# Attention rebuilt key-major in an attention and mixture-of-experts kernel

### What does this kernel compute?

```python
mask = q_bucket[:, :, :, None] == k_bucket[:, :, None, :]
scores = scale * np.matmul(q, k.transpose(0, 1, 3, 2))
scores = np.where(mask, scores, -1000000000.0)
scores = scores - np.max(scores, axis=-1, keepdims=True)
attn = np.exp(scores)
attn = attn / (np.sum(attn, axis=-1, keepdims=True) + 1e-09)
attn_out = np.matmul(attn, v)
...
x = attn_out.transpose(0, 2, 1, 3).reshape(1536, 512)
h = x @ w_in                                   # 512 -> 2048
g = np.where(h >= 1, h, np.where(h <= -1, 0.0, (h + 1) ** 2 / 4.0))
x = g @ w_out                                  # 2048 -> 512
# then a router takes the top 2 of 8 experts (512 -> 1024 -> 512, relu)
# for each token and mixes them by softmax weights
```

### What was edited?

Scores are made twice. A first product of high parts alone (two matmuls, 76 rows) is query-major and serves only the row maximum. The maximum, negated, is transposed to a row and put into the high operand as a further contraction row. The second product is key-major (128 keys x 768 queries, in two halves of 384, four fp32r matmuls), and its exponential is directly what the values need, so the probabilities are not transposed. The values are the stationary operand (64 columns), once for each half of the queries: the first half goes to output partitions 0 to 63, the second to 64 to 127, 385 f32 columns each. Row sums are made by GpSimd, which adds up the probability tiles, and by a matmul with ones for each head and half. The hash bits come by two matmuls of 384 f32 columns in place of six of 12 columns, and the masks need no transpose. The output is feature-major, so the transposes ahead of the dense layers go. The reciprocal is now of 128 x 384 elements a head, in two pieces. A head's maximum is taken one head ahead of its key-major scores, its operands two heads ahead, and there are three operand buffers in place of two.

```diff
--- before.py
+++ after.py
...
+        a2 = mem("op_a2", OP, F32R)
+        b2 = mem("op_b2", OP, F32R)
+        a0 = mem("op_a0", OP, F32R)
+        b0 = mem("op_b0", OP, F32R)
+        Pr = mem("probs_T", [P, 3, 2, HC + 1], F32)
+        acc = mem("probs_sum", [P, 2, HC], F32)
...
+        ST_BANKS = 3
+        ps_pv = (ps_s[:, 3 * BANK:], ps_p)
+
+        def st_half(i):
+            return ps_s[:, (i % ST_BANKS) * BANK:(i % ST_BANKS) * BANK + HC]
...
+            def copy_mask(n):
+                sp.wait_ge(s_masks_made, n + 1)
+                sp.dma_start(A[n % 3][D:K_MAX, 1].bitcast(F32),
+                             A[n % 3][K_MAX:K_MAX + NF2, 0].bitcast(F32)).then_inc(s_mask_dup, 16)
+
+            def copy_k(n):
+                sp.wait_ge(s_hi_made, 2 * n + 1)
+                sp.dma_start(A[n % 3][0:D, 1].bitcast(F32), Bo[n % 3][D:2 * D, 1].bitcast(F32)).then_inc(s_k_dup, 16)
+
+            def copy_q(n):
+                sp.wait_ge(s_hi_made, 2 * n + 2)
+                sp.dma_start(Bo[n % 3][0:D, 0].bitcast(F32), A[n % 3][0:D, 0].bitcast(F32)).then_inc(q_dup[n % 2], 16)
+
...
+            for p in range(-2, HEADS):
+                if p >= -1 and exists(p + 1):
+                    load_v(p + 1)
+                if exists(p):
+                    first_raw(p)
+                if exists(p + 3):
+                    load_raw(p + 3)
+                if exists(p + 2):
+                    copy_mask(p + 2)
+                    copy_k(p + 2)
+                    copy_q(p + 2)
...
+            pool.memset(a0[:].bitcast(F32), 0.0)
+            pool.memset(a1[:].bitcast(F32), 0.0)
+            pool.memset(a2[:].bitcast(F32), 0.0)
+            pool.memset(Pr[:, :, :, HC:], GUARD / S).then_inc(s_opz_made, 1)
...
+            def add_probs(n, t):
+
+                pool.wait_ge(s_exp_done, 2 * (QT * n + t + 1))
+                g = QT * n + t
+                if t == 1:
+                    wait(pool, s_sum_done, n)
+                    pool.tensor_tensor(acc[:], Pr[:, (g - 1) % 3, :, 0:HC], Pr[:, g % 3, :, 0:HC],
+                                       ALU.add).then_inc(s_acc_made, 1)
+                else:
+                    pool.wait_ge(s_acc_made, 5 * n + t - 1)
+                    pool.tensor_tensor(acc[:], acc[:], Pr[:, g % 3, :, 0:HC], ALU.add).then_inc(s_acc_made, 1)
+
+            for n in range(HEADS):
+                first_hi(n)
+                if n > 0:
+                    add_probs(n - 1, QT - 1)
+                add_probs(n, 1)
+                first_lo(n)
+                for t in range(2, QT - 1):
+                    add_probs(n, t)
+            add_probs(HEADS - 1, QT - 1)
...
+            def exp(g):
+
+                if g >= 3:
+                    act.wait_ge(s_pv_done, g - 2)
+                    act.wait_ge(s_acc_made, acc_read(g - 3))
+                for x in range(2):
+                    act.wait_ge(s_st_done, 2 * g + x + 1)
+                    act.activation(Pr[:, g % 3, x, 0:HC], st_half(2 * g + x), ACT.Exp, scale=SCALE).then_inc(s_exp_done, 1)
+
+            def mean_copy(n):
+                act.wait_ge(s_pv_done, QT * (n + 1))
+                act.copy(vm[:, n % 2:n % 2 + 1], ps_pv[n % 2][:, HC:HC + 1]).then_inc(s_vm_made, 1)
+
+            def sum_copy(n):
+
+                act.wait_ge(s_sum_done, n + 1)
+                wait(act, s_o_done, 2 * n)
+                act.activation(L[:], ps_o[:, 0:HC], ACT.Identity, bias=guard[:, 0:1]).then_inc(s_l_made, 1)
...
+            def row_max(n, t):
+                dve.wait_ge(s_mx_done, QT * n + t + 1)
+                dve.reduce_max(m_[:, n % 2, t:t + 1], ps_h[:, 0:S], AX_X).then_inc(s_max_made, 1)
+
+            def row_shift(n, x):
+
+                js = slice(HALF * x, HALF * (x + 1))
+                dve.wait_ge(s_max_made, QT * n + HALF * (x + 1))
+                dve.tensor_scalar(nm[:, n % 2, js], m_[:, n % 2, js], NO_MATCH, -1.0, ALU.max, ALU.mult).then_inc(s_nm_made, 1)
+
+            def rinv(n, x):
+                dve.wait_ge(s_l_made, n + 1)
+                cols = slice(HC // 2 * x, HC // 2 * (x + 1))
+                dve.reciprocal(L[:, cols], L[:, cols]).then_inc(s_rinv_made, 1)
+
+            def head_out(n, x):
+
+                rows = slice(D * x, D * (x + 1))
+                dve.wait_ge(s_rinv_made, 2 * (n + 1))
+                dve.wait_ge(s_vm_made, n + 1)
+                dve.scalar_tensor_tensor(out=xt_of(n, x), in0=ps_pv[n % 2][rows, 0:HC].rearrange("p (j t) -> p j t", j=HALF),
+                                         scalar=vm[rows, n % 2:n % 2 + 1],
+                                         in1=L[rows, :].rearrange("p (j t) -> p j t", j=HALF),
+                                         op0=ALU.add, op1=ALU.mult).then_inc(s_o_done, 1)
...
+            def row_T(n, x):
+
+                pe.wait_ge(s_nm_made, 2 * n + x + 1)
+                if x == 1:
+                    pe.wait_ge(s_row_made, 2 * n + 1)
+                elif exists(n + 1):
+                    pe.wait_ge(s_masks_made, n + 2)
+                else:
+                    pe.wait_ge(s_l_made, n - 1)
                 for j in range(HALF):
+                    ins = pe.transpose(ps_o[0:1, j * P:(j + 1) * P], nm[:, n % 2, HALF * x + j:HALF * x + j + 1], ident[:])
+                ins.then_inc(s_nm_T, 1)
+
...
+            def row_sums(n):
+
+                pe.wait_ge(s_acc_made, 5 * (n + 1))
+                if exists(n + 3):
+                    pe.wait_ge(s_tb_copied, 2 * (n + 3) + 1)
+                elif exists(n + 1):
+                    pe.wait_ge(s_row_made, 2 * (n + 2))
+                else:
+                    pe.wait_ge(s_l_made, n)
+                for x in range(2):
+                    ins = pe.matmul(ps_o[D * x:D * (x + 1), 0:HC], ones64[:], acc[:, x, :], start=True, stop=True)
+                ins.then_inc(s_sum_done, 1)
+
...
+            def max_scores(n, t):
 
                 if t == 0:
+                    pe.wait_ge(s_hi_made, 2 * (n + 1))
+                    pe.wait_ge(s_k_dup, 16 * (n + 1))
+                    pe.wait_ge(s_mask_dup, 16 * (n + 1))
+                wait(pe, s_max_made, QT * n + t)
+                for lo, w in ((0, BANK), (BANK, SB_B)):
+                    keys = A[n % 3][0:K_MAX, 1, lo // P:(lo + w) // P, :].rearrange("p j t -> p (j t)")
+                    ins = pe.matmul(ps_h[:, lo:lo + w], A[n % 3][0:K_MAX, 0, t, :], keys, start=True, stop=True)
+                ins.then_inc(s_mx_done, 1)
+
+            def scores_T(n, t):
 
                 if t == 0:
+                    pe.wait_ge(s_lo_made, 2 * (n + 1))
+                    pe.wait_ge(q_dup[n % 2], 16 * (n // 2 + 1))
+                for x in range(2):
+                    i = 2 * (QT * n + t) + x
+                    if t == 0:
+                        pe.wait_ge(s_row_made, 2 * n + x + 1)
+                    if i >= ST_BANKS:
+                        pe.wait_ge(s_exp_done, i - ST_BANKS + 1)
+                    pe.matmul(st_half(i), A[n % 3][0:ROW + 1, 1, t, :], q_cols(n, x)[0:ROW + 1, :], start=True, stop=False)
+                    queries = Bo[n % 3][:, 0, HALF * x:HALF * (x + 1), :].rearrange("p j t -> p (j t)")
+                    pe.matmul(st_half(i), Bo[n % 3][:, 1, t, :], queries, start=False, stop=True).then_inc(s_st_done, 1)
+
+            def values(g):
+
+                n, t = g // QT, g % QT
+                pe.wait_ge(s_exp_done, 2 * (g + 1))
                 if t == 0:
+                    pe.wait_ge(v_in[n % 2], 16 * (n // 2 + 1))
+                    wait(pe, s_o_done, 2 * (n - 1))
+                for x in range(2):
+                    ins = pe.matmul(ps_pv[n % 2][D * x:D * (x + 1), 0:HC + 1], V[:, n % 2, t, :], Pr[:, g % 3, x, :],
+                                    start=(t == 0), stop=(t == QT - 1))
                 ins.then_inc(s_pv_done, 1)
 
             pe.wait_ge(s_projz_made, 3)
+            pe.wait_ge(s_opz_made, 6)
+            for p in range(-2, HEADS):
+                for t in range(QT):
+                    if exists(p + 1) and t < QT - 1:
+                        max_scores(p + 1, t)
+                    if t == 0 and p > 0:
+                        values(QT * p - 1)
+                    if exists(p):
+                        scores_T(p, t)
+                        if t > 0:
+                            values(QT * p + t - 1)
+                    if t in (0, 2) and exists(p + 2):
+                        raw_T(p + 2, t // 2)
+                    if t == 1 and exists(p - 1):
+                        row_sums(p - 1)
+                    if t == 3 and exists(p + 2):
+                        bits(p + 2)
+                    if t == 4 and exists(p + 1):
+                        max_scores(p + 1, QT - 1)
+                        row_T(p + 1, 0)
+                    if t == 5 and exists(p + 1):
+                        row_T(p + 1, 1)
+            values(QT * HEADS - 1)
...
-            for kc in range(KC):
-                x_T(0, kc)
-            pe.wait_ge(s_o_done, HEADS)
```

(167 more changed lines are left out.)

375 lines of the change are left out of this document (168 added, 207 removed).

### What did one profiled run look like?

The page is one execution under the profiler, slowest core; times in us unless marked ns, Lnnn a source line. Parts: engine busy times, 40 slices in busy tenths (PEclk is TensorE's granted clock), DMA queues, the critical chain, the costliest instruction groups (busy, mean ns, idle before and its releaser), DMA issues.

```text
span 1040.0 us, 16595 instructions
## 1 busy us (share of the span) xinstructions
PE 948.7 (91%) x5500; PEld 820.4 (79%) x5501; DVE 460.6 (44%) x958; ACT 386.2 (37%) x678; POOL 318.8 (31%) x213
## 2 busy tenths in 40 slices
PE   6999999999999899999999995299999999999970
PEld 6898988989988788888888784188888888888860
DVE  4887867778878322322332324352222222222234
ACT  3555645555555433444343434022222222222210
POOL 1112022021121122221331151570062356764745
PEclk9999989999999999999999997599999999999995
DMA  4334333253249400000110015781191679987748
GB/s 120 94 80 119 99 95 85 72 140 94 78 118 263 115 1 1 1 1 1 41 41 1 1 61 196 241 291 40 40 344 60 213 245 359 309 276 260 255 135 269
DMA packets 95889, 136.59 MB, mean 131 GB/s; under 512 B 30832, under 2 KB 52848, under 8 KB 95856
## 3 DMA queue, kind: packets, MB, share of 16 engines
q1 hardware_dynamic: 69424, 71.14, 22.8%
q0 software_dynamic: 18368, 50.34, 15.3%
q10 hardware_dynamic: 8064, 14.68, 4.1%
HBM read 103.11 MB, written 26.74 MB: 125 GB/s over the span
## 4 chain that ended last, share of the span: by engine, by line
PE 77%; DVE 6%; DMA 6%; POOL 4%; issue 3%; ACT 1%; SPq 1%; POOLq 0%; DVEq 0%; ACTq 0%
PE ps_scores L1344 13%; PE ps_o L1368 13%; PE ps_o L1165 9%; DMA qk_raw<-in_k_dram 5%; PE ps_scores L1145 5%; PE ps_scores L1237 4%; PE ps_scores L1239 4%; PE ps_scores L1238 4%; PE ps_scores L1353 2%; PE ps_a L1153 2%; PE ps_prep L1104 2%; PE ps_a L1224 2%; PE ps_a L1226 2%; PE ps_a L1225 2%; PE ps_b L1153 2%
## 5 line engine op out<-in xcount | busy, mean ns | idle before, releaser
L495 POOL TENSOR_TENSOR w_lo<-w_raw,w_hi 128x2048 fp32r<-128x2048 f32 (+1 forms) x44 | 168.0, 3825 | 345.5 <-DMA w_raw<-in_moe_w_out_dram 263.8
L1165 PEld LDWEIGHTS ps_o<-v_in,probs_T 128*128 128x128 f32 x1152 | 138.5, 194 | 16.6 <-DVE probs_T L833 11.3
L1165 PE MATMUL ps_o<-v_in,probs_T 128*128 128x64 f32 x1152 | 144.6, 276 | 3.4 <-DVE probs_T L833 2.2
L516 POOL TENSOR_TENSOR h_gate<-h_quad,h_over 128x512 f32<-128x512 f32 x48 | 61.8, 1288 | 218.7 <-ACT h_quad L676 218.7
L1031 DVE TENSOR_SCALAR h_relu<-ps_scores 128x512 f32<-128x512 f32 x27 | 18.7, 691 | 235.2 <-PE ps_scores L1344 235.2
L636 ACT ACTIVATE probs<-ps_scores,row_bias,row_scale 128x768 f32<-128x768 f32 x96 | 95.7, 997 | 5.8 <-DVE row_bias L828 5.3
L823 DVE TENSOR_REDUCE row_max<-ps_scores 128x1 f32<-128x768 f32 x96 | 91.4, 952 | 12.8 <-PE ps_scores L1145 11.3
L899 DVE TENSOR_TENSOR gT_lo<-h_gate,gT_hi 128x512 fp32r<-128x512 f32 x48 | 33.2, 693 | 129.7 <-ACT gT_hi L679 129.7
L1368 PE MATMUL ps_o<-w_hi,h_T_hi 128*128 x216 | 87.2, 404 | 0.0
L1344 PE MATMUL ps_scores<-w_hi,x_T_hi 128*128 x216 | 84.9, 393 | 1.5 <-DVE x_T_lo L1026 1.5
L1344 PE MATMUL ps_scores<-w_lo,x_T_hi 128*128 x216 | 84.7, 392 | 0.0
(11 more groups left out here) (204 smaller groups left out, 1824.7 us busy)
## 6 DMA issues: line engine op xcount, KB each, us to landing
w_raw<-in_moe_w_dram SPq DMA_DIRECT2D x32, 1024.0 KB, 7.0
w_hi<-in_moe_w_dram POOLq DMA_DIRECT2D x28, 1024.0 KB, 8.0
done_dram<-zero_row SPq DMA_DIRECT2D x1, 7936.0 KB, 31.3
x_rows<-rows_dram ACTq DMA_DIRECT2D x29, 256.0 KB, 5.0
done_dram<-y_rows ACTq DMA_DIRECT2D x27, 256.0 KB, 3.0
w_hi<-in_moe_w_in_dram POOLq DMA_DIRECT2D x8, 512.0 KB, 4.5
w_hi<-in_moe_w_out_dram POOLq DMA_DIRECT2D x8, 512.0 KB, 5.2
w_raw<-in_moe_w_in_dram SPq DMA_DIRECT2D x8, 512.0 KB, 5.1
```

The costliest lines, as they stand in the source:

```text
L495: return pool.tensor_tensor(w_lo[:, slot, bass.ds(at, n)], w_raw[:, slot, bass.ds(at, n)], w_hi[:, slot, bass.ds(at, n)].bitcast(F32), ALU ...
L516: pool.tensor_tensor(gate[:], quad[:], over[:], ALU.add).then_inc(s_gate_made, 1)
L1165: ins = pe.matmul(ps_o[:, t * D:(t + 1) * D], PT[:, j, :], V[:, u, j, :], start=(j == 0), stop=(j == QT - 1))
```

### How long did it take before?

| What | Value |
|---|---|
| Median of 3 runs | 1047.66 us (1044.96 to 1047.9) |
| Span of the profiled execution | 1040.0 us |
| TensorE busy | 948.7 us (91%) |
| VectorE busy | 460.6 us (44%) |
| ScalarE busy | 386.2 us (37%) |
| GpSimd busy | 318.8 us (31%) |
| Last values matmuls of attention start | 343.67 us |
| First dense matmul starts | 347.49 us |
| TensorE, VectorE, ScalarE busy in 200:250 us | 47.68, 39.04, 27.56 us |

### What did the forecast say?

The prediction took TensorE to bound attention. From 1047 us it subtracted 35 for attention and 8 around the dense layers, added 10 for filling the pipeline, giving 1014, and leaned to 1018 us, range 985 to 1052 us.

### What happened to the run time?

Run time went down by 3.8%.

The changed kernel takes 1003.76 us (median of 4 runs, 1002.73 to 1007.28) against 1047.78 us (median of 4 runs of the kernel before, 1044.96 to 1056.31). The ratio is 0.9616, with a 95% interval from 0.9578 to 0.9653.

What follows compares the result with a forecast made beforehand.

Steps and rivals of the forecast that it cites:

- the bound (TensorE in attention): Attention stage before the change: TensorE busy 47.7 of 50 us in a stretch, 16 heads taking some 323 us.
- a tile's values: Attention, per tile: two f32 matmuls of 385 columns, 1.22 us in sequence, 0.61 to 0.9 us if column halves overlap.
- a head at 18 us: Attention: likely 18 us a head after the change, against about 20.2 us before, 35 us less in all.
- Filling the pipeline: Start of the kernel: filling a pipeline two heads deep, behind more memsets, costs about 10 us.
- the output's transposes and the dense layers: Around and in the dense layers: some 8 us go without the output transposes.
- The wait for the copy of the keys: Ahead of a head's first matmul: the copy of the keys' high part takes 3.6 us, 1 to 2 us waiting.
- a second bound: VectorE in attention: six row maxima of 0.95 us and other work, estimated at 14 to 15 us a head.
- the last lean to 1018: End of the sum: moved up from 1014 to 1018 us for waits in the longer chain.
- the forecast's own parts: Attention before: a tile's scores 0.79, values 1.29, transposes about 0.62 us; a head's bits 1.31, two transpose rounds 0.6 us each.

### Why was the prediction right?

The forecast was 1018 us (985 to 1052), faster; the kernel takes 1003.8 us against 1047.8 us. The direction, the bound (TensorE in attention) and the range came out. The terms of the sum did not come out one by one: errors on both sides nearly cancelled.

**The main cause.** Attention is bound by TensorE, and the change takes 0.68 us of its work off each of 96 tiles: 2.70 us a tile before, 2.02 us after. The transposes of the probabilities (0.62 us) are gone, the values fell from 1.29 to 0.79 us, and the extra product for the maximum costs 0.43 us. The preparation of a head is about 2.6 us in both: its hash bits fell from 1.31 to 0.76 us and the masks' transposes went, while row sums (0.75 us) and the transposes of the maximum came.

By these parts a head falls by 4.1 us, from 18.8 to 14.7 us. Measured it falls from 20.8 to 17.2 us, so both kernels carry waits on top. From the first values to the first dense matmul the kernel before took 323.8 us, with 12.2 us of waits of TensorE and 20.5 us at the lower clock level; the changed one took 270.1 us, with 29.5 and 13.8 us. If the lower level, 1.2 in place of 2.4 GHz, costs half of its time, TensorE's work itself fell by an estimated 68 us (301.4 to 233.7 us), the waits grew by 17 us and the clock's loss shrank by 3 us. That gives the 53.7 us of this stage. The waits that went are those for the loads of the keys (10.0 us before, none after); the waits that came are mostly those for a copy inside SBUF (19.2 us) and for the masks (6.9 us). Which part of the change ended the waits for the loads was not isolated.

**Both halves of the gain are needed.** The values of a tile are two products, one for each half of the queries, and their results go to two column tiles, that is, halves of the array's columns. With another product put between the two, with the same work otherwise, the kernel took 1067.0 us, slower than before. One half of the values then takes 0.79 us, the same as both halves side by side. Accumulated in one column tile, the pair takes 1.44 us. So the two column tiles run at once, and the second adds no time. The Trainium skill, page "TensorE: Matmul & The Clock Gate", section "Part 3: Packing small matmuls — row/col tiling", says that the array can be addressed in tiles and several matmuls run in it concurrently, column tiles among them; the 0.79 against 1.44 us here agree, for f32 and tiles of 64 columns. The other half is the transposes: with six of them put back in each tile, the kernel rose by 45 us, from 988.4 to 1033.5 us. Both of these kernels had the copy that a head waits for replaced by a write of ScalarE, so that its wait could not blur the comparison.

**The sum of the forecast.** It took a tile's values as 0.61 to 0.9 us if the column tiles overlap, or 1.22 us if not, and did not decide between them. The overlap is there (0.79 us); without it the pair costs 1.44 us, since a lone half takes more than the 0.61 us estimated. It put a head at 18 us from 20.2 us, that is the whole stage divided by 16, saving 35 us. Divided in the same way, a head now takes 16.9 us, and the stage gave 53.7 us. This was the largest term off, by 19 us, and off to the good side. The forecast's 18 us a head is near what its parts give without the overlap, 17.2 to 18.3 us. Other terms erred the other way:

- Filling the pipeline was put at 10 us and measures 17.0 us: the first values matmul starts at 40.7 us, not 23.7 us. GpSimd's memsets and selects hold the first transpose until 9.45 us (5.10 us before), and the copy of the first keys and six row maxima in a row, each waited for, follow. All this time the matmuls run at the slower rate: a pair for the maximum takes 0.98 to 1.01 us until 40 us and 0.62 us from 41.8 us on, while in the kernel before the full rate is there from 23.35 us on.
- 8 us were forecast for the output's transposes and the dense layers. The transposes are gone; from the first of them to the first dense matmul it had been 2.4 us. In their place TensorE waits 2.5 us there for the last exponential, which waits for GpSimd's sums and a split of weights, and behind this wait the dense matmuls start 0.43 us apart and not 0.23 us. From the first dense matmul to the end it is 694.7 us after and 692.5 us before. The 32 later transposes gave back about 3 us (0.36 us for four). Against that TensorE is at the lower clock level for 77 us of that stretch, before for 65 us; that these 12 us ate the gain is not shown.
- The wait for the copy of the keys was put at 1 to 2 us a head and measures 1.4 us.
- VectorE was feared as a second bound at 14 to 15 us a head. From 100 to 150 us it is busy 38.3 us of 50, which is 12.9 us of a head of 16.8 us, and waits for TensorE.

Against 35 us saved, 8 us saved and 10 us lost, a forecast of 33 us ahead of the last lean to 1018, the profiles show 53.7 us saved, 2.2 us lost and 17.0 us lost, or 34.5 us. That these two agree so well is luck. The timed medians are 44.0 us apart; the 9.5 us between lie within the spread of the kernel before, and no run assigns them.

**What the forecast had no term for.** Two things. The first is the kernel before: its 20.2 us a head stood against 18.7 us by the forecast's own parts (six tiles of 2.70 us, bits and two rounds of transposes), and the difference is the waits for the loads of the keys and the lower clock level beside them.

The second is that the wait for the keys' copy (192 KB, from SBUF to SBUF, ahead of a head's first matmul) depends on which of two DMA issues comes first. In the changed kernel the copy is mostly issued 0.3 us ahead of 512 KB of weights and lands after 2.6 us. In two heads it was issued behind them: 0.24 us behind (50.86 and 50.62 us) it landed after 5.6 us and cost 4.05 us of waiting, 0.07 us behind (174.39 and 174.32 us) it landed after 3.8 us and cost 2.6 us. Behind both waits the first pair of matmuls took 0.98 us in place of 0.58 us, and the granted clock of these stretches of 50 us is 0.93 and not 1.00: part of them ran at the lower of the two levels, 1.2 in place of 2.4 GHz. With transposes put back in every tile and the copy left as it was, the weights came first in all nine heads from 84 to 283 us, and the kernel took 1106.2 us. With GpSimd's issue held back until the copy had landed it took 1043.2 us. The Trainium skill, page "DMA: Bandwidth & Descriptors", section "Issuing engines are not separate DMA queues", says that DMAs started by different engines run on the same 16 engines and interleave; this trace agrees, with 5.4 against 2.6 us for the same 192 KB. With the copy replaced by ScalarE's write, the kernel took 988.35 us, 15.4 us faster than the change as made.

What stays open: how the 63 us that the issue order was worth divide between the longer wait and the lower clock behind it. No run held one of them alone. Read from the traces, the wait is 2.8 us a head longer (3.8 against 1.0 us), and a clock of 0.90 to 0.93 in place of 1.00 costs an estimated 2 us of a head of 24.6 us; the two add up to about the 4.6 us measured.

### What carries over to other kernels?

If a stationary operand has only 64 columns, give two independent moving halves to the two column tiles and put them side by side in the order of TensorE. A full-width matmul between them takes the whole gain of the overlap away, here 63 us. Where a short SBUF to SBUF copy stands right in front of a matmul, look which large transfers are issued within a few tenths of a microsecond of it, and hold them back or have an engine write the data; when work is added or taken elsewhere, that order can flip and move the time by as much as the work itself (here 63 us for the order, 45 us for the transposes). And before a stage is forecast, add up its parts: where they fall short of its measured time, waits are in it that the change may end or bring.

### What did the runs show of the hardware?

- An f32 matmul of 385 columns with 64 stationary columns takes about 0.65 us as a further one in the same tile (1.44 - 0.79 us), and 0.79 us when it stands alone between matmuls of the whole array. The 0.14 us between them was not isolated.
- A copy of 192 KB from SBUF to SBUF landed after 2.5 to 3.1 us where it was issued 0.2 us or more ahead of GpSimd's load of 512 KB, and after 4.7 to 5.7 us where it was issued 0.2 to 0.6 us behind it. That holds for every head from 50 to 300 us, but for the one issued 0.07 us behind (3.8 us), of the changed kernel and of four runs (one column tile, the halves apart, the transposes put back with and without the load held back).
- The length of a wait of TensorE alone does not tell whether its clock falls. Ahead of a head of the changed kernel, waits of 2.6 and 4.05 us had matmuls at the lower level behind them, and waits of 1.0 to 1.3 us did not. In the kernel before, four waits of 1.2 to 1.4 us had them, and two of 2.0 and 2.1 us did not. Three transposes behind a wait of 1.35 us and behind one of 2.02 us, in the kernel before:

```profile
132.96 0.90 PE L1095 MATMUL ps_prep<-ident,qk_raw 128*128 128x128 f32 x3 [1.35 <-DMA qk_raw<-in_k_dram]
...
51.95 0.52 PE L1095 MATMUL ps_prep<-ident,qk_raw 128*128 128x128 f32 x3 [2.02 <-DMA qk_raw<-in_k_dram]
```

- VectorE's reciprocal of 128 x 192 f32 takes 1342 ns, twice a head, more than a maximum over 768 columns (953 ns).
